# Turning attention probabilities in 64x64 quarters of the array instead of full 128x128 transposes

### What is the reference?

```python
# attention: batch 4, heads 8, sequence 576, head size 64, window 128
scores = scale * np.matmul(q, k.transpose(0, 1, 3, 2))
bias = slopes[:, None, None] * (-np.abs(rel).astype(np.float32))[None, :, :]
mask = (rel >= 0) & (rel < window)
scores = np.where(mask, scores + bias[None], -1000000000.0)
scores = scores - np.max(scores, axis=-1, keepdims=True)
attn = np.exp(scores)
attn = attn / (np.sum(attn, axis=-1, keepdims=True) + 1e-09)
attn_out = np.matmul(attn, v)
...
# dense layer: x is 2304 x 512, w_in 512 x 2048, w_out 2048 x 512
h = x @ w_in
g = np.where(h >= 1, h, np.where(h <= -1, 0.0, (h + 1) ** 2 / 4))
x = g @ w_out
...
# routed layer: 8 experts; out = x where x @ w_skip <= 0
```

### What does the change do?

The six transposes of a group become 24 products of 64x64 with a 64x64 piece of the unit matrix, each in one quarter of the array. The two PSUM banks for turned blocks now hold one half of the queries each, no longer one pair of heads each. The copies to SBUF read a bank and write it into the old layout in runs of 64, and the turn of a group starts when both copies of the group before are done, where the transposes of each pair waited for one. Both completion signals now come behind the last products of the group.

```diff
+        def turned_to(g, qh):
+            return probsT[:, g % 2].rearrange("p m (b a n) -> p m b a n", b=KB, n=HQ)[:, :, :, qh, :]
+        def turned_from(qh):
+            return TURN[qh][:, 0:KB * P].rearrange("p (m b n) -> p m b n", m=PAIRS, n=HQ)
...
-                nc.scalar.activation(probsT[:, g % 2, 0], TURN[0][:, 0:KB * P], ACT.Copy).then_inc(s["pt_act"], 1)
+                nc.scalar.activation(turned_to(g, 0), turned_from(0), ACT.Copy).then_inc(s["pt_act"], 1)
...
-                nc.vector.tensor_copy(probsT[:, g % 2, 1], TURN[1][:, 0:KB * P]).then_inc(s["pt_dve"], 1)
+                nc.vector.tensor_copy(turned_to(g, 1), turned_from(1)).then_inc(s["pt_dve"], 1)
...
                 pe.wait_ge(s["scaled"], HG * (g + 1))
+                after(pe, s["pt_act"], g)
+                after(pe, s["pt_dve"], g)
                 for m in range(PAIRS):
-                    after(pe, s["pt_dve" if m else "pt_act"], g)
                     for b in range(KB):
-                        o = P * (KB - 1 - b)
-                        end = pe.transpose(TURN[m][:, o:o + P], probs[:, g % PZ, m, b].rearrange("p r n -> p (r n)"), ident)
-                    end.then_inc(s["pt_done"], 1)
+                        o = HQ * (KB * m + KB - 1 - b)
+                        for qh in range(2):
+                            rows = slice(HQ * qh, HQ * qh + HQ)
+                            for r in range(2):
+                                end = pe.matmul(TURN[qh][HQ * r:HQ * r + HQ, o:o + HQ], probs[rows, g % PZ, m, b, r, :], ident[rows, rows], start=True, stop=True)
+                            if m == PAIRS - 1 and b == KB - 1:
+                                end.then_inc(s["pt_done"], 1)
```

### Where does the old version spend its time?

How to read it: one execution, slowest core, us unless ns; L and a number is a source line. 1 busy time by engine, 2 the same in 40 slices (tenths; PEclk the granted TensorE clock), 3 DMA queues, 4 the chain that set the end, 5 groups by cost and what they waited for, 6 DMA issues and landing times.

```text
span 505.7 us, 11561 instructions
## 1 busy us (share of the span) xinstructions
PE 493.6 (98%) x4029; PEld 434.2 (86%) x4029; DVE 351.4 (69%) x1041; ACT 215.8 (43%) x580; POOL 221.0 (44%) x292
## 2 busy tenths in 40 slices
PE   6999999999999999999999999999999999999995
PEld 4787787988998999989999899998899998999984
DVE  4899899646643788745888448885478874588843
ACT  5999899646524222323222342223422233322232
POOL 4979998843322233225333243333433332433333
PEclk9999999999999999999999999999999999999998
DMA  8688987165000200031000210002010002100021
GB/s 283 210 284 264 293 291 238 61 229 229 3 0 21 105 1 1 1 62 62 0 0 0 62 62 0 0 0 62 0 62 0 0 0 62 64 1 2 0 64 66
DMA packets 22428, 39.78 MB, mean 79 GB/s; under 512 B 3040, under 2 KB 4576, under 8 KB 22384
## 3 DMA queue, kind: packets, MB, share of 16 engines
q1 hardware_dynamic: 21184, 38.59, 23.2%
q10 hardware_dynamic: 688, 0.52, 0.3%
q0 software_dynamic: 512, 0.08, 0.1%
HBM read 30.45 MB, written 8.74 MB: 78 GB/s over the span
## 4 chain that ended last, share of the span: by engine, by line
PE 96%; DMA 1%; issue 1%; DVE 1%; POOL 0%; SPq 0%; ACT 0%; DVEq 0%
PE bank L1115 14%; PE bank L1117 13%; PE bank L1116 13%; PE bank L1219 13%; PE bank L1220 13%; PE bank L1218 13%; PE both L1172 6%; PE bank L1146 6%; PE bank L1135 5%; DMA q_sb<-in_q 1%; POOL probs L460 0%; PE both L1249 0%; DVE both L995 0%; ACT x_rows_sb L639 0%; DVE probs L788 0%
## 5 line engine op out<-in xcount | busy, mean ns | idle before, releaser
L510 POOL TENSOR_TENSOR g_hl<-g_tmp,g_hl 128x384 fp32r<-128x384 f32 x96 | 118.8, 1238 | 260.4 <-ACT g_hl L655 246.3
L649 ACT ACTIVATE g_tmp<-g_tmp 128x384 f32<-128x384 f32 x96 | 50.3, 524 | 210.0 <-DVE g_tmp L933 210.0
L1115 PE MATMUL bank<-xt_h,win_h 128*128 128x384 f32 x384 | 130.0, 339 | 0.4 <-issue 0.4
L1117 PE MATMUL bank<-xt_h,win_l 128*128 128x384 f32 x384 | 129.5, 337 | 0.0
L1116 PE MATMUL bank<-xt_l,win_h 128*128 128x384 f32 x384 | 128.9, 336 | 0.0
L1220 PE MATMUL bank<-wout_h,g_hl 128*128 128x512 f32 x288 | 113.6, 395 | 0.0
L1219 PE MATMUL bank<-wout_l,g_hl 128*128 128x512 f32 x288 | 113.5, 394 | 0.0
L1218 PE MATMUL bank<-wout_h,g_hl 128*128 128x512 f32 x288 | 112.6, 391 | 0.0
L933 DVE TENSOR_SCALAR g_tmp<-bank 128x384 f32<-128x384 f32 x96 | 53.0, 552 | 72.2 <-PE bank L1117 71.4
L844 DVE CUSTOM_DVE_ANT_0 both<-x_rows_sb,gates 128x512 f32<-128x512 f32 x90 | 96.7, 1115 | 0.0
L938 DVE TENSOR_TENSOR g_tmp<-bank,g_tmp 128x384 f32<-128x384 f32 x96 | 53.5, 558 | 50.6 <-ACT g_tmp L649 50.6
(11 more groups left out here) (85 smaller groups left out, 502.9 us busy)
## 6 DMA issues: line engine op xcount, KB each, us to landing
shifted_v<-in_v SPq DMA_DIRECT2D x19, 256.0 KB, 3.1
v_sb<-in_v SPq DMA_DIRECT2D x18, 256.0 KB, 3.7
q_sb<-in_q SPq DMA_DIRECT2D x17, 256.0 KB, 3.8
k_sb<-in_k SPq DMA_DIRECT2D x16, 256.0 KB, 4.9
x_rows<-x_rows_sb SPq DMA_DIRECT2D x5, 769.5 KB, 5.2
out<-x_rows_sb SPq DMA_DIRECT2D x5, 768.0 KB, 3.7
gates<-in_gs_rows SPq DMA_DIRECT2D x3, 768.0 KB, 13.7
win_raw<-in_w_in SPq DMA_DIRECT2D x8, 256.0 KB, 5.1
```

What stands on the lines that cost most here:

```text
L510: nc.gpsimd.tensor_tensor(g_hl[:, f % 4, 1, :], g_tmp[:, f % 2, :], g_hl[:, f % 4, 0, :].bitcast(F32), ALU.subtract).then_inc(s["g_lo"], 1)
L1115: pe.matmul(dst, ah, bh, start=(i == 0), stop=False)
L1117: last = pe.matmul(dst, al, bh, start=False, stop=end)
```

### What were the times without the change?

| what | value |
|---|---|
| median of three runs | 508.29 us |
| the profiled execution: its time, its span | 507.43 us, 505.7 us |
| granted TensorE clock, mean (share of full speed) | 0.997 |
| busy share of the span: TensorE, VectorE, ScalarE, GpSimd | 98%, 69%, 43%, 44% |
| busy in 40 to 60 us, of 20 us: TensorE, VectorE, ScalarE, GpSimd | 19.12, 18.37, 18.32, 18.13 us |
| DMA engines busy in 40 to 60 us | 0.90, at 288 GB/s |
| share of the ending chain: turns (L1146), scores (L1135), mixing (L1172) | 5 to 6% each |
| first and last start of a turn | 12.4 us, 100.3 us |

### Did it help?

Run time went up by 7.3%.

The kernel takes 546.03 us (median of 6 runs, 545.42 to 547.33) against 508.59 us before: ratio 1.0725, 95% interval [1.0696, 1.0753]. It is 37 us slower, far outside the forecast range.

What follows compares the result with a forecast made beforehand. TensorE bounded attention, with VectorE setting the pace afterwards: the step falls from 2.28 to about 2.20 to 2.23 us, over 36 groups 1.8 to 2.9 us. About 2.3 us less gave 506.0 us, range 503.0 to 511.0.

Steps and rivals of the forecast that it cites:

- The time of the turn: Attention, TensorE: 24 quarter products as 48 instructions at 14.5 ns would take 0.70 us a group against 0.81 us.
- The way in which it was to end slower: Turn in attention: at 22 ns an instruction it takes 1.06 us, kernel 517 us; slower by over 0.5% had chance 0.23.
- TensorE's step would fall by about 0.11 us to 2.17 us: Attention, TensorE's time from one turn to the next: 2.28 us before, less the turn's saving from 0.81 to 0.70 us.
- The next limit, VectorE at 2.19 us a group: Attention: VectorE's unchanged work would set the pace after the change, holding the step at about 2.20 to 2.23 us.
- VectorE's copy would hold up the start of a turn: Start of each turn: it must now wait for VectorE's copy, which before ended 0.05 us behind the turn's start.
- The copies kept their size: Copies after the turn: they move as many elements, so VectorE's work stays the same, 2.19 us a group.
- nine tenths busy: Attention: GpSimd and the DMA engines are about nine tenths busy, so TensorE's whole gain cannot be kept.

### Why was the prediction wrong?

**The main cause.** In attention TensorE runs out of instructions. The change puts 84 more into each of the 36 groups (weight loads and products went from 108 to 192), in unrolled code. TensorE then stops at places a multiple of 256 instructions apart, 19 times for more than 0.4 us, 31.2 us in all from 20 to 130 us (from the start of one instruction to that of the next), against 1.7 us before. It goes on 1.2 to 1.55 us after a 16,384 byte packet of its program has landed. A run of 256 instructions took 4.70 us on the mean, where before 5.36 us went by with TensorE busy. With about 195 instructions in a group, semaphores counted, a group takes 195/256 x 4.70 = 3.6 us in place of 2.3 us. Over the 29 or so groups between 22 and 126 us that is about 37 us; the first dense product came 38.3 us later, and the kernel 37 us.

**What shows it.** With the turn left as six full transposes, and only the scores cut into three times as many short products for the same columns (172 loads and products in a group), in alternating quarters of the array, the kernel took 535.8 us, 5.1% more than before, with 23.1 us of standstills on the same grid of 256 and none elsewhere. With the change kept, but one instruction in place of two for each quarter product (144 in a group), it took 521.0 us, 2.1% more; part of that was waiting for GpSimd, which had to write a bf16 copy. So TensorE stands still for the number of short instructions, not for the kind of turn. Fewer instructions alone don't bring the time back: with two quarter products joined into one of half the array (144 in a group too) the standstills are gone, and the kernel still took 532.3 us, since 24 instructions of the turn then took 1.49 us.

**The time of the turn was right.** The forecast took 14.5 ns for an instruction from the end of the mixing and came to 48 x 14.5 = 0.70 us. After the change the chain of waits has 0.70 us for the 48 (`43.59 0.70 PE bank L1158 x48`). The way in which it was to end slower, that the short instructions would not keep that pace over 48 of them, did not come about either. The loss lay between the instructions, not in how long the turn takes.

**The step that failed** is "TensorE's step would fall by about 0.11 us to 2.17 us". It summed the busy times of TensorE and put the supply of instructions at nothing, without a reason. In its place the runs showed 4.70 us for 256 instructions, about 3.6 us a group and not 2.17. Before the change the next instruction was nearly always there, at 108 loads and products in 2.3 us. A sign stood in the trace before: one standstill that ends at 57.67 us, at instruction 2241, on the very grid of the later ones (1.2 us from start to start). The chain of waits before has it as

```profile
56.79 0.88 issue
```

Another was the instruction queue in the list of DMA queues before, 20 to 90 us: 13 packets of 16 KB in 70 us, one in 5.4 us.

```profile
q8 instruction: 13, 0.21, 1.2%
```

**The next limit, VectorE at 2.19 us a group, never came into play.** It has pauses in most steps and waits for TensorE: from 20 to 120 us 19.0 us for the scores alone. That VectorE's copy would hold up the start of a turn, now that the turn waits for both copies, cost nothing by itself: the kernel before with only these waits and signals took 509.1 us, ratio 1.0005 [0.9985, 1.0024]. The copies kept their size as forecast: VectorE's 547 ns became 550 ns, ScalarE's 470 ns became 478 ns, with runs of 64 in the output.

**The DMA engines** were called nine tenths busy, a possible limit. They became idler, 0.56 busy in place of 0.84 in the stretch up to the dense layer, with about as many bytes in a longer time (19.2 and 18.9 MB): the loads of the values wait, by the kernel's semaphores, for TensorE's mixing, and the other loads are issued behind them in order.

**The clock** follows and leads little. In attention the granted clock is 0.92 on the mean: it is at the lower of its two levels, 1.2 GHz, in five stretches of 3.4 us. All five begin in the last 0.6 us of one of the five longest standstills (2.4 to 3.0 us) or up to 1.1 us behind it. The 16 score instructions of a group take 1.28 us there (39.05 us) and 0.65 us elsewhere (60.07 us), twice as long, so these 17 us make up most of the 11.7 us by which TensorE's busy time grew. They cost little beyond the wait: runs of 256 instructions with such a stretch in them took 4.50 us on the mean, the others 4.77 us. Three of them ended 1.9 to 2.1 us after the next packet had landed, where 1.2 to 1.55 us would have done; that is about 2 us of the 38, an estimate. The kernel with short score products in alternating quarters had a clock of 0.97 and two such stretches, and needed 4.77 us for 256 instructions, no less than the 4.70 us here.

**The supply in blocks.** The Trainium skill's page "Runtime: NRT & Kernel Launch", section "Instruction fetch mechanics", says that each engine streams its program in blocks of 16 KiB, 256 instructions, by a DMA queue of its own. The trace agrees: the packets are 16,384 bytes, the grid is 256. The Trainium skill's same section also says that crossing a block is "mostly hidden", since instructions are dispatched more slowly than they are filled in. In this kernel that isn't so: TensorE worked off its quarter products at 14.5 ns for a load and a product, 7 ns an instruction, and was supplied at 4.70 us/256 = 18 ns. The measurement decides.

**What stays open:** why a block takes 4.7 us on the mean. The packet itself needs about 1 us, and its use starts 1.2 to 1.55 us after it landed; the rest passes between the entry into a block and the start of the next block's packet, 1.2 to 4.0 us. The trace after points to the data loads on the same DMA engines. In eight blocks these engines were at most 0.1 busy with other queues in the first 1.2 us after the entry (by their packets' times), and the next packet began after 1.2 to 1.6 us in seven of them (4.0 us in the eighth). In 13 blocks they were 0.8 or more busy, and it began after 1.3 to 3.5 us, 2.45 us on the mean. That is a relation read from one trace and not an experiment: a kernel with fewer loads during attention was not run, and neither was attention in a loop.

### What carries over to other kernels?

Count instructions as well as durations: in unrolled code divide the time of a step by its instructions, weight loads counted, and compare with what the instruction queue delivered in the densest stretch seen, here 256 in 4.7 us on the mean, 18 ns each. Splitting products to use the array better makes them short, and in this kernel short instructions bought nothing beyond that rate. When the releaser of idle time is "issue", number the instructions: gaps a multiple of 256 apart, each with a packet of the instruction queue landed shortly before its end, point to the supply.

### What did the runs show of the hardware that was not expected?

Fp32 products of 64x64 that follow one another in the same quarter took 32 ns an instruction (1.53 us for 48), in alternating quarters 16 ns (0.71 us for 45). Products of 64 rows by 128 columns with the same 64 moving columns took 62 ns (1.49 us for 24), so that half as many instructions needed twice the time.

The dense loop was not loaded again: in the kernel after, TensorE goes through the loop over the dense chunks four times, from 202.5 to 471.5 us, 712 instructions each time (711 of the last pass were recorded). The last packet of its program before the end of the loop starts at 253.5 us, and from 255 to 475 us the list of DMA queues has no row for instructions at all. So a loop body of nearly three blocks of 256 stayed loaded:

```profile
q1 hardware_dynamic: 3045, 6.01, 9.3%
q0 software_dynamic: 352, 0.01, 0.1%
```
